# Routing of a mixture of experts: rows of the first unit first, gates gathered per token

## What was changed

- The rows of `x2` are stored in DRAM in partition order: token (b, c, p) goes to row p*24 + c*4 + b, and the ids follow. `find_rest` turns these ids back into output rows.
- The route first makes only the two columns of unit 0's rows (`rhs_first`, `first_ps`), and GpSimd starts their gathers; the numbers of all other groups follow, and tiles are known by a key (expert times 32 plus the tile within the expert).
- The one-hot matrix is built in four parts, three on VectorE and one on ScalarE, where it was three parts, two on VectorE.
- The gates are found per token after the first block of unit 0, stored to `gate_dram`, and gathered by GpSimd in `gate_of` and `gate_of_solo`; the products for the gates are gone.
- The load of the first unit's w1 is issued by SyncE, where ScalarE issued it.

```diff
-                pool.iota(consts["ids"][:, :].rearrange("p (c b) -> p c b", b=B), pattern=[[P, CH], [S, B]], base=1,
-                          channel_multiplier=1, **imp).then_inc(tables_made, 1)
+                pool.iota(consts["ids"][:, :], pattern=[[1, NT]], base=1, channel_multiplier=NT,
+                          **imp).then_inc(tables_made, 1)
...
-    x2_tiles = x2_dram.rearrange("(b c p) d -> b c p d", b=B, p=P)
+    x2_tiles = x2_dram.rearrange("(p c b) d -> b c p d", b=B, p=P)
...
+        id_ps = y_ps[0][:, 0:COLS]
+        GROUP = NT // 4
+        KEYS = 32.0
         apart = poly[:, :, :].rearrange("p a f -> p (a f)")[:, 0:GROUP * P].rearrange("p (n s) -> p n s", n=GROUP)
         PART = NT // 2
 
...
             act.activation(norm[:, 0, :], sumsq[:, :], ACT.Sqrt).then_inc(norm_made, 1)
-            act.wait_ge(h_done, KF * CH)
-            act.wait_ge(units_known, 1)
-            e = act.value_load(expert_at[0:1, 0:1], min_val=0, max_val=E - 1)
-            load_unit(act, w_raw, w1, w1_loaded, e, 0)
-            act.activation(table_in[:, :], bias[:, 0:1], ACT.Exp, scale=0.0)
             act.wait_ge(slot_made, 1)
-            for n in range(2 * GROUP, NT):
-                far = act.activation(apart[:, n - 2 * GROUP, :], row128[:, :], ACT.Square, bias=slot[:, n:n + 1], scale=-1.0)
+            for n in range(3 * GROUP, NT):
+                far = act.activation(apart[:, n - 3 * GROUP, :], row128[:, :], ACT.Square, bias=slot[:, n:n + 1], scale=-1.0)
             far.then_inc(last_hot, 1)
             act.wait_ge(last_hot, 1)
-            act.activation(oh_slot[:, 2 * GROUP:NT, :], apart[:, :, :], ACT.Relu, bias=ones[:, 0:1],
+            act.activation(oh_slot[:, 3 * GROUP:NT, :], apart[:, :, :], ACT.Relu, bias=ones[:, 0:1],
                            scale=-2.0).then_inc(last_hot, 1)
+            act.activation(table_in[:, :], bias[:, 0:1], ACT.Exp, scale=0.0)
             act.wait_ge(w1_loaded[0], 16)
             for n in range(SPLITS):
                 cols = slice(n * STEP, (n + 1) * STEP)
                 act.activation(unit_h[:, cols], unit_raw[:, cols], ACT.Copy).then_inc(w1_high, 1)
-                if n == 0:
-                    act.wait_ge(shifted, 1)
-                    act.activation(ex[:, :, :], below[:, :, :], ACT.Exp).then_inc(ex_made, 1)
+
+        def raise_logits(act):
+            act.wait_ge(shifted, 1)
+            act.activation(ex[:, :, :], below[:, :, :], ACT.Exp).then_inc(ex_made, 1)
...
-            fill(pe, h_ps[1], ident, 33)
-            for third in (0, 2, 1):
-                pe.wait_ge(ids_placed, 1 if third == 0 else 2)
-                if third == 2:
+            fill(pe, h_ps[1], ident, 20)
+            pe.wait_ge(ids_placed, 1)
+            for group in range(4):
+                if group == 3:
                     pe.wait_ge(last_hot, 2)
                 else:
-                    pe.wait_ge(slot_hot, third + 1)
-                for n in range(third * GROUP, (third + 1) * GROUP):
-                    last = pe.matmul(id_ps, oh_slot[:, n, :], rhs_id[:, n, :], start=(n == 0), stop=(n == 2 * GROUP - 1))
-                if third == 0:
-                    fill(pe, h_ps[1], ident, 2)
+                    pe.wait_ge(slot_hot, group + 1)
+                for n in range(group * GROUP, (group + 1) * GROUP):
+                    last = pe.matmul(first_ps, oh_slot[:, n, :], rhs_first[:, n, :], start=(n == 0), stop=(n == NT - 1))
+                if group < 2:
+                    fill(pe, h_ps[1], ident, 1)
             last.then_inc(ids_turned, 1)
-            fill(pe, h_ps[1], ident, 13)
-            turn_gates(pe, 0)
-            fill(pe, h_ps[1], ident, 6)
-
...
+            fill(pe, h_ps[1], ident, 12)
+            pe.wait_ge(y_copied, NT)
+            for at in (0, PART):
+                pe.wait_ge(ids_placed, 2 + at // PART)
+                for n in range(at, at + PART):
+                    last = pe.matmul(id_ps, oh_slot[:, n, :], rhs_id[:, n, :], start=(n == 0), stop=(n == NT - 1))
+            last.then_inc(ids_turned, 1)
+            fill(pe, h_ps[1], ident, 8)
+
...
 
             experts_wide = iota_e[:, :].unsqueeze(1).to_broadcast([P, NT, E])
 
@@ -1077,8 +1068,8 @@
             dve.wait_ge(last_logits_kept, B)
             dve.wait_ge(ew_l_made, KF + IN_LATE + NPIECE)
             step(dve.tensor_reduce(top[:, :], logits[:, :, :], AX.X, ALU.max))
-            step(dve.tensor_tensor(cand[:, :, :], logits[:, :, :], wide(top[:, :], E), ALU.is_equal))
-            step(dve.scalar_tensor_tensor(out=cand[:, :, :], in0=cand[:, :, :], scalar=-float(E),
+            step(dve.tensor_tensor(cand[:, :, :], logits[:, :, :], wide(top[:, :], E), ALU.not_equal))
+            step(dve.scalar_tensor_tensor(out=cand[:, :, :], in0=cand[:, :, :], scalar=float(E),
                                           in1=experts_wide, op0=ALU.mult, op1=ALU.add))
             step(dve.tensor_reduce(pick[:, :], cand[:, :, :], AX.X, ALU.min))
...
+            later(dve.memset(key_last[:, E:E + 1], 4 * E * KEYS))
             step(dve.tensor_tensor(below[:, :, :], logits[:, :, :], wide(top[:, :], E), ALU.subtract))
...
@@ -1096,50 +1088,27 @@
             later(dve.tensor_scalar(npair[:, 1, :], npair[:, 0, :], ROUND, None, ALU.add))
             step(dve.tensor_scalar(ntile[:, 1, :], ntile[:, 0, :], ROUND, None, ALU.add))
             later(dve.tensor_tensor_scan(pend[:, :], npair[:, 1, :], rounder[:, :], 0.0, ALU.add, ALU.subtract))
-            step(dve.tensor_tensor_scan(tend[:, :], ntile[:, 1, :], rounder[:, :], 0.0, ALU.add, ALU.subtract))
-            later(dve.tensor_tensor(past[:, :, :], wide(tile_ids[:, 0:COLS // 2], E),
-                                    pend[:, :].unsqueeze(1).to_broadcast([P, COLS // 2, E]), ALU.is_ge))
             step(dve.tensor_scalar(pair_rows[:, :], npair[:, 1, :], ROUND, 2.0, ALU.subtract, ALU.mult))
-            later(dve.tensor_reduce(unit_of[:, :], past[0:1, 0:NPAIR, :], AX.X, ALU.add))
-            step(dve.scalar_tensor_tensor(out=solo[:, :], in0=ntile[:, 1, :], scalar=ROUND, in1=pair_rows[:, :],
-                                          op0=ALU.subtract, op1=ALU.subtract))
-            dve.tensor_scalar(expert_at[:, 0:NPAIR], unit_of[:, :], float(E - 1), None, ALU.min).then_inc(units_known, 1)
-            later(dve.scalar_tensor_tensor(out=base[:, :], in0=tend[:, :], scalar=ROUND, in1=ntile[:, 1, :],
-                                           op0=ALU.add, op1=ALU.subtract))
-            later(dve.scalar_tensor_tensor(out=solo_end[:, :], in0=pend[:, :], scalar=-2.0, in1=tend[:, :],
-                                           op0=ALU.mult, op1=ALU.add))
-            step(dve.tensor_tensor(past_solo[:, :, :], past[:, :, :],
-                                   solo[:, :].unsqueeze(1).to_broadcast([P, COLS // 2, E]), ALU.mult))
-            later(dve.tensor_tensor(solo_at[:, :], solo_end[:, :], solo[:, :], ALU.subtract))
-            later(dve.tensor_scalar(is_solo, solo_ids[:, :], solo_end[:, E - 1:E], None, ALU.is_lt))
-            step(dve.tensor_reduce(skipped[:, :], past_solo[:, :, :], AX.X, ALU.add))
-            later(dve.tensor_tensor(upto[:, :, :], wide(solo_ids[:, :], E),
-                                    solo_at[:, :].unsqueeze(1).to_broadcast([P, E, E]), ALU.is_ge))
-            step(dve.tensor_tensor(group_at[:, :].rearrange("p (j t) -> p j t", t=2),
-                                    tile_ids[:, :].rearrange("p (j t) -> p j t", t=2), wide(skipped[:, :], 2), ALU.add))
-            step(dve.tensor_tensor(upto[:, :, :], upto[:, :, :],
-                                   pair_rows[:, :].unsqueeze(1).to_broadcast([P, E, E]), ALU.mult))
-            step(dve.tensor_reduce(solo_group[:, :], upto[:, :, :], AX.X, ALU.add))
-            step(dve.tensor_tensor(solo_group[:, :], solo_group[:, :], solo_ids[:, :], ALU.add))
-            step(dve.copy_predicated(group_at[:, ST - E:ST], is_solo, solo_group[:, :]))
+            step(dve.tensor_tensor(past[:, :, :], wide(tile_ids[:, 0:COLS // 2], E),
+                                   pend[:, :].unsqueeze(1).to_broadcast([P, COLS // 2, E]), ALU.is_ge))
+            step(dve.tensor_reduce(unit_of[:, :], past[:, :, :], AX.X, ALU.add))
+            dve.tensor_scalar(expert_at[:, 0:NPAIR], unit_of[0:1, 0:NPAIR], float(E - 1), None, ALU.min).then_inc(units_known, 1)
+            later(dve.scalar_tensor_tensor(out=key_first[:, :], in0=unit_of[:, 0:1].to_broadcast([P, 2]), scalar=KEYS,
+                                           in1=tile_ids[:, 0:2], op0=ALU.mult, op1=ALU.add))
 
             dve.wait_ge(ranked, 1)
-            step(dve.scalar_tensor_tensor(out=place[:, :, :], in0=wide(base[:, :], NT), scalar=float(P),
-                                          in1=rank_ps.rearrange("p (e n) -> p e n", e=E), op0=ALU.mult, op1=ALU.add))
-            step(dve.tensor_tensor(place[:, :, :], place[:, :, :], onehot[:, :, :], ALU.mult))
```

(188 more changed lines are left out.)

54 lines of the change are left out of this document (17 added, 37 removed).

## What the kernel has to compute

```python
logits = xn @ en.T / tau                    # x2 rows and embeddings, each over its norm
expert_idx = np.argmax(logits, axis=1)
probs = np.exp(logits - logits.max(-1, keepdims=True))
probs /= probs.sum(-1, keepdims=True) + 1e-09
gate_w = probs[np.arange(N), expert_idx]
for e in range(E):                          # E = 8, F = 1024
    mask = expert_idx == e
    h = np.maximum(x[mask] @ w1[e], 0.0)
    out[mask] = gate_w[mask, None] * (h @ w2[e])
```

## Baseline

| | before |
|---|---|
| median of three runs | 826.48 us (826.41 to 826.95) |
| the profiled execution | 826.58 us, span 824.8 us |
| busy share of the span | PE 99%, VectorE 78%, ScalarE 62%, GpSimd 26% |
| granted TensorE clock | 0.999 of full speed |
| route, first step on VectorE | 519.77 us |
| gathers of unit 0 issued on GpSimd | 536.34 us (1.15 us) and 537.79 us (1.20 us) |
| gate copy of unit 0 and first output store on GpSimd | 549.20 us, 558.48 us |
| w1 load of unit 0 issued, first high part made (ScalarE) | 526.00 us, 533.96 us |

### One profiled run, no edit

How to read it: one execution, slowest core, us unless ns; L and a number is a source line. 1 busy time by engine, 2 the same in 40 slices (tenths; PEclk the granted TensorE clock), 3 DMA queues, 4 the chain that set the end, 5 groups by cost and what they waited for, 6 DMA issues and landing times. The chain is left out here.

```text
span 824.8 us, 18130 instructions
## 1 busy us (share of the span) xinstructions
PE 812.7 (99%) x5870; PEld 740.4 (90%) x5871; DVE 639.7 (78%) x984; ACT 510.7 (62%) x1067; POOL 214.6 (26%) x239
## 2 busy tenths in 40 slices
PE   8999989999999999999999999999999999999997
PEld 7777768889999999999999999899999999999997
DVE  8999849999998998999899999765446364736554
ACT  5666777667667666665766766735446364636554
POOL 6325534321111111111111333033222223222211
PEclk9999999999999999999999999999999999999999
DMA  8999953225325223424332667569896859793540
GB/s 238 256 279 268 319 155 92 72 58 187 107 92 175 93 98 116 140 89 140 127 102 89 203 198 254 203 206 395 327 333 238 301 185 386 254 388 131 189 140 34
DMA packets 86142, 157.91 MB, mean 191 GB/s; under 512 B 8027, under 2 KB 23533, under 8 KB 86096
## 3 DMA queue, kind: packets, MB, share of 16 engines
q1 hardware_dynamic: 58384, 100.82, 37.8%
q10 hardware_dynamic: 23744, 45.69, 15.6%
q0 software_dynamic: 3968, 10.82, 3.6%
HBM read 117.97 MB, written 40.70 MB: 192 GB/s over the span
## 5 line engine op out<-in xcount | busy, mean ns | idle before, releaser
L1342 POOL TENSOR_TENSOR ew_l<-ew_raw,ew_h 128x512 fp32r<-128x512 f32 x48 | 62.3, 1298 | 272.4 <-DVE poly L1569 268.1
L1262 PE MATMUL y_ps<-wout_h,g_h 128*128 128x392 f32 (+1 forms) x388 | 131.9, 340 | 0.4 <-DVE g_l L1560 0.4
L1264 PE MATMUL y_ps<-wout_h,g_l 128*128 128x392 f32 (+1 forms) x388 | 131.4, 339 | 0.0
L1263 PE MATMUL y_ps<-wout_l,g_h 128*128 128x392 f32 (+1 forms) x388 | 131.3, 339 | 0.0
L1262 PE MATMUL h_ps<-xT_h,win 128*128 (+1 forms) x288 | 113.3, 394 | 1.2 <-DVE diff L1550 0.8
L1264 PE MATMUL h_ps<-xT_h,win 128*128 (+1 forms) x288 | 113.4, 394 | 0.0
L1263 PE MATMUL h_ps<-xT_l,win 128*128 (+1 forms) x288 | 112.8, 392 | 0.0
L1749 DVE SCALAR_TENSOR_TENSOR ex_hT_l<-e_bank,ex_hT_h 128x512 fp32r<-128x512 f32 x48 | 33.2, 691 | 100.3 <-ACT ex_hT_h L2033 100.3
L1569 DVE COPY_PREDICATED poly<-large,diff 128x512 f32<-128x512 uint8 x96 | 72.0, 750 | 17.5 <-DVE poly L1565 17.5
L1450 ACT ACTIVATE g_h<-poly 128x512 fp32r<-128x512 f32 x96 | 61.5, 640 | 30.9 <-DVE poly L1569 30.8
L1936 PE MATMUL e_bank<-ex_xT_h,w_ex 128*128 128x256 f32 x285 | 80.0, 281 | 0.0
(11 more groups left out here) (257 smaller groups left out, 1981.9 us busy)
## 6 DMA issues: line engine op xcount, KB each, us to landing
w_raw<-in_w ACTq DMA_DIRECT2D x26, 1536.0 KB, 11.4
ew_raw<-in_w SPq DMA_DIRECT2D x48, 256.0 KB, 2.7
w_h<-ew_h SPq DMA_DIRECT2D x48, 256.0 KB, 2.2
w_l<-ew_l SPq DMA_DIRECT2D x48, 256.0 KB, 2.0
w_ex<-w_h SPq DMA_DIRECT2D x8, 1536.0 KB, 7.9
w_ex<-w_l SPq DMA_DIRECT2D x8, 1536.0 KB, 13.3
kv_sb<-in_kv SPq DMA_DIRECT2D x24, 384.0 KB, 6.2
krT_sb<-in_krT SPq DMA_DIRECT2D x44, 192.0 KB, 5.9
```

The lines of the kernel that those rows point to most:

```text
L1262: pe.matmul(out, lh, rh, start=start, stop=False, skip_group_check=apart)
L1263: pe.matmul(out, lh, rl, start=False, stop=False, skip_group_check=apart)
L1264: return pe.matmul(out, ll, rh, start=False, stop=stop, skip_group_check=apart)
L1342: pool.tensor_tensor(ew_l[:, slot, :], raw, ew_h[:, slot, :].bitcast(F32), ALU.subtract).then_inc(ew_l_made, 1)
```

## Expected

The path from the logits to unit 0's first product, led by VectorE, was taken as the bound. VectorE ending at 538.7 us put that product near 541.6, 1.9 us off; forecast 824.5 us, 8 in 10 between 823.2 and 826.3.

## Measured

Change in run time: +0.41%.

| | before | after |
|---|---|---|
| median | 827.46 us (20 runs, 825.86 to 835.79) | 830.28 us (20 runs, 826.39 to 837.59) |
| ratio | | 1.0041, 95% interval 1.0025 to 1.0057: slower by 0.4% |
| profiled execution, its span | 826.58 us, 824.8 us | 829.35 us, 827.6 us |
| its mean granted TensorE clock | 0.999 | 0.996 |
| GpSimd busy share | 26% | 32% |

What follows compares the result with a forecast made beforehand.

Steps and rivals of the forecast that it cites:

- The path through the route, and what the change takes from it: In the route, unit 0's row numbers come at about 531.8 us against 535.21; VectorE ends its first-stage work at 538.7.
- The opening of the second stage: Behind the first stage, unit 0's transposes begin near 539.7 us and its first product comes near 541.6.
- Its term for TensorE: At the end of the first stage, TensorE's id products and eight fillers end near 539.0 us.
- The 1.9 us forecast: At unit 0's first product: it comes near 541.6 us against 543.52 before, 1.9 us off.
- Gates landing by 554 us, ahead of the scaling that stood at 556.96: Behind unit 0's first product, gates come by gathers of about 1 us each and land by 554 us, before the scaling.
- only the first product counts: Behind unit 0's first product, at 543.52 us before, TensorE is almost without gaps, so time counts only if it moves.
- The way to the slower side: In each of 12 units, gate gathers hold up ScalarE's scaling by some 0.3 us, giving 828 us; slower had chance 0.10.

## Looking back

### Why the prediction was wrong

The prediction was 824.5 us, with 1 in 10 for a slower kernel; measured were 830.28 us against 827.46 us before. The main cause of the slower time is TensorE's clock: it fell to 1.2 GHz in the route, and all engines waited for filler products (matmuls that only keep TensorE busy) that ran at half speed. With wider products and six more fillers, which kept the clock at 2.4 GHz in 11 of 12 runs, the same change took 827.15 us beside 827.58 us for the kernel before (ratio 1.0004, 0.9990 to 1.0019), where the plain change had a ratio of 1.0041 (1.0025 to 1.0057). That the change brings no gain even then has a second cause: at the start of the second stage TensorE waits for transfers.

- **The path through the route, and what the change takes from it: right.** The prediction had the row numbers of unit 0 (the first pair of 128-row tiles) 3.4 us earlier and VectorE done with the first stage at 538.7 us. In the trace they are 3.7 us earlier, both counted from the route's first step, and VectorE was done at 538.13.
- **The opening of the second stage (the block with the expert products), put at 539.7 us with the first product at 541.6: the step that failed first.** Its term for TensorE, products and eight fillers ending near 539.0, is the one that was mis-sized: it had no room for a lower clock. In the changed kernel these fillers (16 matmuls) took 3.54 us, at a granted clock of 0.50 for the most part, and ended at 541.07; with the clock kept whole they took 2.00 us. The first product came at 543.75 us, 0.92 us later than before when both are counted from the same product of the route; with the clock whole it came 1.49 us earlier than before. The 1.9 us forecast was thus nearly there, and the clock took 2.41 us. With the eight fillers left out the stage opened at 539.06 us, 2.46 us earlier, at half clock too, which shows that they were what everyone waited for.
- **That a fallen clock costs this much is seen inside one kernel.** In one set of 35 runs of the kernel before, the 20 with a mean clock of 0.998 or more have a median of 826.54 us, the other 15 one of 830.41 us; in another set of 23 it is 826.80 us for 12 and 828.85 us for 11. The changed kernel had 3 of 20 runs at 0.998 or more, and its other 17 have a median of 830.71 us, little above the 830.41. So by the first set most of the change of the median is that runs with a fallen clock became the rule. Where a run's clock fell is known of the profiled executions alone: it fell in the route in the changed kernel and in its four variants without added fillers (one execution of each), and not in the kernel before nor in the two variants with 128 columns and more fillers.
- **Why the clock falls: open.** What TensorE did before the fall was 24 products of 2 columns among fillers, where it was 24 of 32 columns and later 24 of 64. A mean clock of 0.998 or more was had by 4 of 44 runs of three kernels with 2-column products, 10 of 24 with 32 columns, 11 of 12 with 128 columns and more fillers, and 20 of 35 and 12 of 23 of the kernel before. A second kernel with 128 columns and more fillers had only 7 of 12; in its profile the clock fell behind an idle time of TensorE of 3.36 us, well after the route. In the changed kernel the fall came in stretches where the record has TensorE busy all the time (2.00 of 2.00 us), so the record's busy share did not announce it. The kernel that kept the clock changed width and fillers at once; which of the two does more was not separated. The Trainium skill, "TensorE: Matmul & The Clock Gate", section "What's actually happening", has the half-rate clock as the default that activity releases. The trace shows the two levels (0.50 and 1.00); a fall with the engine recorded as busy it shows as well, and no run here says by what rule.
- **Gates landing by 554 us, ahead of the scaling that stood at 556.96: failed by 7 us.** The prediction priced a gather by GpSimd's 1 us. The store of the gates took 4.3 us to land, the gathers began at 553.42, and the second took 6.7 us from issue to landing. ScalarE stood 3.56 us and scaled at 561.38; the rows of unit 1 stood behind it in its queue, and TensorE idled 2.31 us. With the clock whole this wait was 1.70 us and ate the gain of 1.49 us: unit 1's first product came 0.35 us later than in the kernel before. The Trainium skill, "DMA: Bandwidth & Descriptors", section "Anatomy of one DMA", gives about 2 us of fixed cost; the shortest landing of a gate gather here was 2.2 us, the median 5.8, so under a loaded DMA (a share of 0.87 to 1.03 while these two landed) the measurement decides.
- **The wait that nobody priced.** With the scaling moved out of the way, the 2.31 us went and TensorE waited 1.9 us for expert 1's second weights instead (2.5 us with 32-column products added). With these loaded first, and no gates at all, it waited 3.36 us because unit 1's first weights were late, at a DMA share of 1.02 to 1.04. In the kernel before, those second weights landed at 569.4 us (issued at 551.70, 17.7 us to landing) and TensorE began on them at 569.62: they came just in time. The change also has them issued 1.5 us later, counted from the same product. A stage that opens 1.5 us sooner runs into its loads; the prediction's sentence that only the first product counts, because TensorE is almost without gaps behind it, was wrong. Whether another order of the loads would give the gain back was not tried.
- **The way to the slower side: right in kind, wrong in place.** The prediction's strongest rival had 0.3 us of gate wait in each of 12 units, for 828 us. There was one wait of ScalarE for gates of 3.56 us at the first scaling and one of 0.7 us later; from 600 to 800 us TensorE was busy throughout in both kernels. The clock stood in no rival.

Two cautions. Medians of the kernel before were 827.46, 827.15 and 827.58 us in three sets of runs, and those of the kernels here are spread by clock falls; of the six altered kernels only the one with the clock kept whole has an interval narrow enough (0.0029 wide) to carry the verdict on the time; the others are told by their traces. And at equal clock no gain is seen: the 9 runs of that kernel with a mean clock of 0.999 or more have a median of 827.10 us, the 9 such runs of the kernel before beside it 826.37 us; the difference of 0.7 us is not clear of noise in so few runs.

### What to carry to other kernels

Before shortening a path, look at what arrives just in time behind it: here a load was used 0.2 us after it landed, so a path 1.5 us shorter bought a wait and no time. Fillers that hold a clock are work like any other when all engines meet at the end of a stage: price them at half clock too, and after making products narrow look at the granted clock over many runs, not at one profile. A gather's price is its landing under the load of that moment; put nothing urgent behind its consumer in an in-order queue.

### What was not expected of the hardware

- TensorE's clock fell with hardly any idle time in the record: from 527.42 us on it was recorded as busy without a gap, with 24 products of 2 columns and fillers, and from 531 to 533 us the granted clock was 0.50.
- In the kernel without gates the clock was 0.50 from 563 to 565 us, right behind 3.36 us in which TensorE had no work; behind the 2.31 us of idle time in the changed kernel it stayed at 1.00.
- A gather of one 4-byte value per row took 6.7 us to land at about 555 us, when the DMA share was near 1; the largest such landing was 8.7 us and the smallest 2.2 us. Gathers of whole rows in the same kernel had a median of 6.5 us: the small size bought little.
